# First head of a fused attention and MoE kernel: order of its loads, and who places its key parts and key bits

## What was changed

For head 0 alone, four things differ. (1) SyncE issues the loads of its queries and keys first, then the two small loads of the projections, then the queries and keys of head 1, and the values of both last. (2) The high key parts come into `k_ext[0:64]` by a ScalarE copy and not by a transfer; the copy into `k_pair[0:64]` stays a transfer. (3) VectorE writes the key bits straight from PSUM into `k_ext[64:96]` and the query bits into `q_ext[64:96]`, two instructions of 32 partitions, where one instruction of 64 partitions and a transfer did it. (4) On VectorE the bits of head 0 come behind the small initialising writes, which stood behind them.

```diff
--- before.py
+++ after.py
@@ -392,9 +392,6 @@
 
         @block.sync
         def _(sp):
-            for part in range(2):
-                sp.dma_start(proj_sb[D * part:D * part + D, :], proj).then_inc(proj_in, 16)
-
             def load_qk(h, first=False):
                 if not first:
 
@@ -416,7 +413,8 @@
 
             def place_head(h, first=False):
                 sp.wait_ge(qk_hi_done, h.i + 1)
-                move(k_ext[h.side][0:D, :], q_ext[h.side][D:2 * D, :]).then_inc(k_hi_placed, 16)
+                if not first:
+                    move(k_ext[h.side][0:D, :], q_ext[h.side][D:2 * D, :]).then_inc(k_hi_placed, 16)
                 move(k_pair[h.side][0:D, :], q_ext[h.side][D:2 * D, :]).then_inc(k_hi_placed, 16)
 
                 sp.wait_ge(prep_free, lo_use(h, first))
@@ -426,8 +424,9 @@
                 sp.wait_ge(k_lo_placed, h.i * 16 + 16)
                 move(qk_lo[h.side][D:2 * D, :], q_ext[h.side][0:D, :]).then_inc(q_hi_placed, 16)
 
-                sp.wait_ge(prep_free, hash_use(h, first))
-                move(k_ext[h.side][XR:XR + HB_ROWS, :], q_ext[h.side][XR + HB_ROWS:XR + 2 * HB_ROWS, :]).then_inc(k_bits_placed, 16)
+                if not first:
+                    sp.wait_ge(prep_free, hash_use(h, first))
+                    move(k_ext[h.side][XR:XR + HB_ROWS, :], q_ext[h.side][XR + HB_ROWS:XR + 2 * HB_ROWS, :]).then_inc(k_bits_placed, 16)
 
             w_in_loads = w_in.rearrange("(l j p) f -> l p j f", p=P, l=LOADS)
             w_out_loads = w_out.rearrange("(l j p) d -> l p j d", p=P, l=LOADS)
@@ -443,8 +442,11 @@
                 s -= DC // j1
                 return w2_v[e, :, j2 * s:j2 * (s + 1), :]
 
+            load_qk(Head(0, 0), first=True)
+            for part in range(2):
+                sp.dma_start(proj_sb[D * part:D * part + D, :], proj).then_inc(proj_in, 16)
+            load_qk(Head(0, 1), first=True)
             for side in range(2):
-                load_qk(Head(0, side), first=True)
                 load_v(Head(0, side), first=True)
             place_head(Head(0, 0), first=True)
 
@@ -767,6 +769,8 @@
             first = Head(0, 0)
 
             high_qk(first, first=True)
+            act.wait_ge(qk_hi_done, 1)
+            a.activation(k_ext[0][0:D, :], q_ext[0][D:2 * D, :].bitcast(F32), ACT.Copy).then_inc(k_hi_placed, 16)
 
             a.activation(back[:, :, 0:D], ident[0:D + 1, 0:D].unsqueeze(1).to_broadcast([D + 1, HEADS, D]), ACT.Copy)
             a.activation(back[:, :, XW], ident[0:D + 1, D:D + 1].to_broadcast([D + 1, HEADS]), ACT.Copy)
@@ -925,6 +929,13 @@
 
             def bits(h, first=False):
                 dve.wait_ge(prep_full, hash_use(h, first))
+                if first:
+                    v.tensor_scalar(k_ext[h.side][XR:XR + HB_ROWS, :], prep_ps[HB_ROWS:2 * HB_ROWS, 0:S], above[HB_ROWS:, :],
+                                    weight[HB_ROWS:, :], ALU.is_gt, ALU.mult).then_inc(k_bits_placed, 16)
+                    dve.wait_ge(k_hi_placed, 32)
+                    v.tensor_scalar(q_ext[h.side][XR:XR + HB_ROWS, :], prep_ps[0:HB_ROWS, 0:S], above[0:HB_ROWS, :],
+                                    weight[0:HB_ROWS, :], ALU.is_gt, ALU.mult).then_inc(prep_free, 1)
+                    return
                 dve.wait_ge(k_hi_placed, h.i * 32 + 32)
                 v.tensor_scalar(q_ext[h.side][XR:XR + 2 * HB_ROWS, :], prep_ps[0:2 * HB_ROWS, 0:S], above[:, :], weight[:, :],
                                 ALU.is_gt, ALU.mult).then_inc(prep_free, 1)
@@ -1080,13 +1091,13 @@
             first = Head(0, 0)
             projections()
             low_qk(first)
-            dve.wait_ge(setup, setup_bits[0])
-            bits(first, first=True)
             places()
             v.tensor_scalar(v_hi[:, :, :, D], zeros[:, 0:2 * C].rearrange("p (a c) -> p a c", a=2), 1.0, None, ALU.add)
             for side in range(2):
                 step(v.tensor_scalar(k_ext[side][MR:MR + 2, :], zeros[MR:MR + 2, 0:1].to_broadcast([2, S]), 1.0, None, ALU.add))
             ones_steps[0] = done[0]
+            dve.wait_ge(setup, setup_bits[0])
+            bits(first, first=True)
             head(first, first=True)
             head(first.next(), second=True)
             head(Head(1, 0))
```

## The computation

```python
# attention: B=2, H=8, S=768, D=64, proj is 64 x 6
q_bits = (einsum('bhsd,dk->bhsk', q, proj) > 0)
k_bits = (einsum('bhsd,dk->bhsk', k, proj) > 0)
mask = bucket(q_bits)[:, :, :, None] == bucket(k_bits)[:, :, None, :]
scores = where(mask, scale * (q @ k.T), -1e9)
attn = exp(scores - max(scores)); attn /= sum(attn) + 1e-9
x = (attn @ v) -> rows of 512                    # 1536 tokens
# MoE: 8 experts, top 1, capacity 384
y[i] = gate[i] * (relu(x[i] @ w1[e]) @ w2[e])
# dense layer, d_ff = 2048
h = y @ w_in; out = (h * clip(h + 3, 0, 6) / 6) @ w_out
```

## The kernel as it stood

| | |
|---|---|
| time, median of 3 runs | 806.08 us (805.66 to 809.78) |
| profiled execution | 804.34 us, span 802.6 us |
| PE busy | 755.7 us (94%) |
| DVE busy | 439.8 us (55%) |
| ACT busy | 357.3 us (45%) |
| POOL busy | 233.1 us (29%) |
| chain that ended last | PE 85%, ACT 4%, POOL 3%, DMA 3%, issue 2%, DVE 2% |

### Profiler output for the unedited kernel

One profiled execution on the slowest core, in us unless ns is written; L12 is line 12 of the kernel. 1 busy time (PEld: TensorE's weight loads), 2 busy tenths in 40 slices (PEclk: granted clock), 3 DMA queues, 4 the chain that ended last, 5 costly groups with the idle time before them and its releaser, 6 DMA issues.

```text
span 802.6 us, 11427 instructions
## 1 busy us (share of the span) xinstructions
PE 755.7 (94%) x4141; PEld 622.3 (78%) x4141; DVE 439.8 (55%) x703; ACT 357.3 (45%) x543; POOL 233.1 (29%) x225
## 2 busy tenths in 40 slices
PE   3899999999999995799999999859999999999998
PEld 2677777777777764799999999748888888888886
DVE  4677777877787788456665555533443223222222
ACT  1454556666555553255665555432332323232223
POOL 3158676576767671321211111100000000000000
PEclk9899999999999998699999999979999999999999
DMA  5674444544544302756666765180010100010001
GB/s 124 186 201 100 108 97 116 116 110 103 119 104 104 87 11 56 252 178 221 197 203 224 258 225 190 57 314 5 0 53 1 52 1 1 1 52 1 1 0 53
DMA packets 70163, 85.97 MB, mean 107 GB/s; under 512 B 42223, under 2 KB 44271, under 8 KB 69616
## 3 DMA queue, kind: packets, MB, share of 16 engines
q1 hardware_dynamic: 64784, 74.99, 32.5%
q0 software_dynamic: 2560, 7.34, 2.8%
q10 hardware_dynamic: 2784, 3.18, 1.1%
HBM read 58.76 MB, written 13.63 MB: 90 GB/s over the span
## 4 chain that ended last, share of the span: by engine, by line
PE 85%; ACT 4%; POOL 3%; DMA 3%; issue 2%; DVE 2%; SPq 0%; POOLq 0%; ACTq 0%; DVEq 0%
PE score_ps L1439 11%; PE score_ps L1441 11%; PE score_ps L1440 11%; PE out_pair L1441 7%; PE out_pair L1439 7%; PE out_pair L1440 7%; PE out_pair L1307 4%; PE score_ps L1254 4%; PE out_pair L1309 3%; PE out_pair L1308 3%; ACT probs L727 3%; PE score_ps L1283 3%; PE out_pair L1331 3%; POOL probs_lo L629 2%; PE score_ps L1291 2%
## 5 line engine op out<-in xcount | busy, mean ns | idle before, releaser
L629 POOL TENSOR_TENSOR probs_lo<-probs,probs_hi 128x768 fp32r<-128x768 f32 x60 | 109.1, 1856 | 89.4 <-ACT probs_hi L731 89.4
L1439 PE MATMUL score_ps<-w_hi,h_hi 128*128 128x512 f32 x320 | 126.1, 394 | 0.4 <-DVE h_lo L1203 0.4
L1441 PE MATMUL score_ps<-w_hi,h_lo 128*128 128x512 f32 x320 | 124.7, 390 | 0.0
L1440 PE MATMUL score_ps<-w_lo,h_hi 128*128 128x512 f32 x320 | 124.6, 389 | 0.0
L1196 DVE SCALAR_TENSOR_TENSOR gated<-tclip,out_pair 128x512 f32<-128x512 f32 x48 | 33.1, 689 | 145.2 <-ACT tclip L858 145.2
L1439 PE MATMUL out_pair<-xT_hi,w_hi 128*128 128x512 f32 (+1 forms) x320 | 112.1, 350 | 0.0
L1441 PE MATMUL out_pair<-xT_hi,w_lo 128*128 128x512 f32 (+1 forms) x320 | 110.9, 347 | 0.0
L1440 PE MATMUL out_pair<-xT_lo,w_hi 128*128 128x512 f32 (+1 forms) x320 | 110.9, 347 | 0.0
L858 ACT ACTIVATE tclip<-out_pair,three 128x512 f32<-128x512 f32 x48 | 33.1, 690 | 146.5 <-PE out_pair L1441 146.5
L934 DVE TENSOR_REDUCE rowmax<-score_ps 128x1 f32<-128x768 f32 x96 | 88.7, 952 | 15.8 <-PE score_ps L1254 15.4
L1141 DVE TENSOR_TENSOR w_lo<-w_raw,w_hi 128x1024 fp32r<-128x1024 f32 x72 | 85.9, 1222 | 18.4 <-ACT w_hi L741 18.0
(11 more groups left out here) (182 smaller groups left out, 1302.1 us busy)
## 6 DMA issues: line engine op xcount, KB each, us to landing
w_raw<-in_moe_w SPq DMA_DIRECT2D x32, 1024.0 KB, 9.3
w_raw<-in_moe_w_in SPq DMA_DIRECT2D x4, 1024.0 KB, 7.9
w_raw<-in_moe_w_out SPq DMA_DIRECT2D x4, 1024.0 KB, 12.5
qk_raw<-in_q SPq DMA_DIRECT2D x16, 192.0 KB, 3.8
qk_raw<-in_k SPq DMA_DIRECT2D x16, 192.0 KB, 3.9
v_raw<-in_v SPq DMA_DIRECT2D x16, 192.0 KB, 2.5
k_ext<-q_ext SPq DMA_DIRECT2D x16, 192.0 KB, 2.6
k_pair<-q_ext SPq DMA_DIRECT2D x16, 192.0 KB, 3.1
```

Source lines behind the costliest of these rows:

```text
L629: g.tensor_tensor(probs_lo[:, kc, :], probs[:, kc, :], probs_hi[:, kc, :].bitcast(F32), ALU.subtract).then_inc(lo_done_p, 1)
L1439: mm(out_tile, lhs[0], rhs[0], start=first, stop=False)
L1440: mm(out_tile, lhs[0], rhs[1], start=False, stop=False)
L1441: return mm(out_tile, lhs[1], rhs[0], start=False, stop=last)
```

## On the chip

Run time stayed within half a per cent, down by 0.26%.

The changed kernel took 804.65 us (median of 20 runs, 802.01 to 808.1) against 806.93 us of the kernel before in 20 runs beside it (804.57 to 809.78): a ratio of 0.9974 (95% interval 0.9964 to 0.9984), or 2.1 us less (1.3 to 2.9). The profiled execution took 803.83 us, span 802.1 us.

The account below looks back on a forecast made before the run. The prediction took TensorE as the bound over the span, but one head's preparation latency in the first 17 us; loads (1.1 us) and bits together start the scores 3.3 us earlier: 806.1 - 3.3 = 802.8 us, range 799.8 to 805.6.

Parts of the forecast that it names:

- The step that TensorE idles in a chain of latencies, and a gain there reaches the end: First 17 us: TensorE idles 4.46 us before the first scores at 16.83; the whole 3.3 us gain should reach the end.
- The step on the bits: Head 0's hash bits: two instructions of about 1.07 us start at 11.3 us, so the scores can start near 13.5.
- the initialising writes should be done in the wait: VectorE before head 0's bits: initialising writes already done in the wait when the bits start at 11.3 us; no separate size.
- The step on the loads: Head 0's loads: transposes near 5.4 us, projections in place at 5.3, low parts near 8.05 instead of 9.12; 1.1 us gained.
- The forecast of 3.3 us: Start of the first scores: near 13.5 us instead of 16.83, 3.3 us earlier, all of it reaching the end.
- The clock as the other side of the range: TensorE's clock: shifted work meets two more half-clock stretches, some 7 us long, worth 3.7 us, ending at 810.2; slower: chance 0.06.

## Afterwards

### Why the prediction was right, and where it was off

**The main cause.** The changed kernel took 804.65 us against 806.93, a ratio of 0.9974 (0.9964 to 0.9984), because its first scores start at 14.15 us instead of 16.83: the latency of the first head's preparation, with nothing to hide it, is 2.68 us shorter, and everything behind follows by semaphores. Of these, 1.85 us lie between the first bits and the first scores, where a second VectorE instruction writes the key bits straight from PSUM in place of a transfer; with the transfer put back alone, 1.18 of them were lost, and the other 0.67 us go to a transfer that was issued and landed sooner once the other parts were changed. Another 0.24 us come from bits that no longer wait for the key parts' transfers, and 0.59 us from the loads. These shares are of the first scores' start. The times do not divide so: the new order of loads alone took 805.28 us (0.9975) with its first scores only 0.64 us earlier, everything but the order took 804.2 us (0.997), and this stays open.

**The step that TensorE idles in a chain of latencies, and a gain there reaches the end** was right. A kernel that went further, with the query bits split in two, the fills ahead of the wait and 65 products that nobody reads in TensorE's idle time, had its first scores at 12.48 us and TensorE at its upper level for most of the first head; it ended at 798.43 us, 1.01% below the kernel before. How much of that each of the two brought is less sure: without the added products it took 803.96 us.

**The step on the bits** (two instructions of 1.07 us and the scores right behind them, 2.2 us) was right: 2.22 us, against 4.07. It let the bits start at the very end of the hash products; they start 0.15 us behind it. Putting the transfer back in the changed kernel moved its first scores to 15.18 us, 3.40 us behind the first bits. That the initialising writes should be done in the wait was right as well: behind the bits, they moved the first row maximum from 1.05 to 2.14 us after the scores' start, with the time at 0.9985 of before, which is not clear of the changed kernel's 0.9974.

**The step on the loads** was the term mis-sized: 1.1 us were forecast and 0.59 came. The low parts are what VectorE makes of queries and keys once ScalarE has their high parts and the projections are split. The forecast had the projections in place at 5.3 us, as if their landing still took 2.0 us. Behind the large loads on their queue they took 3.2 us, VectorE saw them at 6.16 us, and its splitting, not the keys, now sets the low parts (8.53 us instead of the forecast 8.05). Moving the two zero fills ahead of that wait brought the low parts to 7.99 us. With the old order of loads and all else changed, the low parts started at 9.08 and the first scores at 14.71, so the order is worth some 0.56 us at the first scores, and not most of the gain; it varies, for with the new order the low parts started anywhere from 8.31 to 9.13 us.

**The forecast of 3.3 us was too large**: 2.68 us at the first scores, 2.1 us (1.3 to 2.9) in the time. The first scores came 0.65 us later than the forecast 13.5: 0.48 us by the low parts, 0.17 us between the hash products and the scores. That the time shows less than 2.68 us is inside its interval and not shown to be a loss. Of the 1.85 us between the forecast 802.8 and the measured 804.65, 0.8 us is the starting point, 806.1 from three executions where twenty gave 806.93. The range of 799.8 to 805.6 was wider than the gain, so that the time lies in it says little; the timeline says more.

**The clock as the other side of the range.** The prediction feared shifted work that meets two more stretches at half clock. What the profiles show is smaller and goes both ways: in the kernels without added products, TensorE's same work between the first scores and the second head's took 17.9 to 19.7 us, as TensorE reached its upper level at 18.0 to 22.6 us (and fell again) or only at 31 to 36 us. A second effect of 1.1 us was not foreseen: in some executions VectorE's 128x6 instructions last 1.38 and 1.06 us beside GpSimd's, and TensorE waits 0.9 us for them. The changed kernel's two profiles differ by that and by 0.7 us farther on whose cause no run shows. In two runs with one part of the change undone the clock fell behind that very wait, and 1.1 us became 2.5. Together they make a pair of profiles misleading here: its last instructions lie 0.48 us apart, the medians 2.3. What decides in an execution when the clock rises stays open.

### What to carry to other kernels

A small transfer's price belongs to its place in the queue: moved behind the big loads it took 3.2 us to land instead of 2.0, and that, not the big loads, became what the engine waited for. Where a start-up chain is a row of latencies, replace a transfer that moves results between partitions by a second instruction that writes them where they are needed, and put independent small writes into the wait ahead of it. When the chain is short, filling TensorE's idle time with work that nobody reads can pay: 32 added transposes took 2.4 us off here, but nothing that could be measured (0.9998 of before) in the kernel whose wait of 4.5 us remained.

### What the runs showed of the hardware that I had not expected

- The granted clock in the profile can read 1.00 while TensorE is at its lower level: in the first 31 us of the changed kernel, products of 512 columns started 0.43 us apart, and 0.23 us apart later, under the same 1.00. The trace's first record of the clock lies at 30.96 us there, and ahead of it the column says nothing. The spacing of equal products tells the level; the column does from its first record on.
- TensorE began at the lower level in each profile and work raised it: with 24 added transposes ahead of them, from 1.87 us on, the first hash products started 0.23 to 0.26 us apart. The Trainium skill, page "TensorE: Matmul & The Clock Gate", section "What's actually happening", says so: "the default state is throttled, and activity releases the throttle". The traces agree.
- Another order of GpSimd's work around VectorE's 128x6 instructions went with a kernel 8 us slower than the changed one (812.53 us): one of these instructions lasted 2.33 us beside a GpSimd instruction of 2.37 us, and 0.17 us in the heads between. So in this kernel its shape did not tell what it cost; what GpSimd did beside it did.
- Issuing the keys from a second engine's queue did not bring them earlier: the transposes began at 5.20 to 6.12 us with one queue, and at 5.53 and 5.33 us in the two profiles with two.
